# Turning c, loading the seventh weight and filling TensorE's gaps: a different order around the expert products

## The diff under test

The seventh weight is loaded in two halves of 1 MB, with V of round 15 queued between them. Only four of the six groups of c are turned ahead of the products with w2; the fifth is turned behind them, where two repeated products stood, and the sixth behind the fold of the slot outputs, where one stood. The fifth goes through PSUM bank 7. The wait for all of h1z ahead of the products with w2 becomes a wait per pair of experts. The repeated products ahead of the last two w2 weights and between the halves of the last one are gone. GpSimd begins to stage tiles of `cT` after four groups and waits for the rest ahead of tile 3.

```diff
+        def load_half(sp, n, h):
+            w, e = order[n]
+            cols = slice(h * DC * F1 // 2, (h + 1) * DC * F1 // 2)
+            sp.dma_start(slots[slot_of[n]][:, cols], w[e, :, cols]).then_inc(w_loaded[n], 16)
...
+            elif n == RS:
+                pe.wait_ge(w_loaded[n], 16 * 2)
...
+        CT_BANK = (2, 3, 2, 3, 7, 3)
...
             sp.wait_ge(scored, G)
-            load_weight(sp, RS)
+            load_half(sp, RS, 0)
             load_v(G - 1)
+            load_half(sp, RS, 1)
             sp.wait_ge(pv_done, G - 1)
             load_weight(sp, RS + 1)
...
-            pool.wait_ge(ct_out, NG)
+            pool.wait_ge(ct_out, NG - 2)
...
+                    if isinstance(i, int) and i == 3:
+                        pool.wait_ge(ct_out, NG)
                     pool.wait_ge(h_ready, i - 1)
                     stage(i, p)
...
-            pe.wait_ge(c4_ready, 1)
-            for g in range(NG):
+            def turn_c(g):
+
                 wait(pe, ct_out, g - 1)
                 for n in range(4):
-                    last = pe.transpose(psum[:, 2 + g % 2, n * P:(n + 1) * P],
+                    last = pe.transpose(psum[:, CT_BANK[g], n * P:(n + 1) * P],
                                         c4[:, 4 * g + n].rearrange("t a s -> t (a s)"), ident)
                 last.then_inc(ct_turned, 1)
 
-            pe.wait_ge(h1_picked, 4)
+            pe.wait_ge(c4_ready, 1)
+            for g in range(NG - 2):
+                turn_c(g)
+
             for e in range(E):
                 n = E + e
-                if n == 2 * E - 2:
-                    turning(7, 3)
+                if e % 2 == 0:
+                    pe.wait_ge(h1_picked, e // 2 + 1)
                 if n < 2 * E - 1:
                     wait_weight(pe, n)
                 w = weight(n)
                 for c in range(FC1):
                     if n == 2 * E - 1 and c % (FC1 // 2) == 0:
-                        turning(7, 1 + 2 * (c // (FC1 // 2)))
                         pe.wait_ge(w_last[c // (FC1 // 2)], 16)
...
-            turning(7, 2)
+            turn_c(NG - 2)
             pe.wait_ge(y2_out, 1)
-            pe.wait_ge(ct_out, NG)
             for c in range(DC):
                 last = pe.matmul(psum[:, 2, c * NS:(c + 1) * NS], Y2[:, c * P:(c + 1) * P], fold[:, 0:NS], start=True,
                                  stop=True)
             last.then_inc(so_mm, 1)
-            turning(7, 1)
+            turn_c(NG - 1)
             pe.wait_ge(so_out, 1)
...
+            pe.wait_ge(ct_out, NG)
             turning(7, 2)
```

More of the change, by code:

```diff
@@ L428, in _ @@
                 act.wait_ge(ct_turned, g + 1)
-                act.activation(cT[:, g * 4 * P:(g + 1) * 4 * P], psum[:, 2 + g % 2, :], ACT.Copy)\
+                act.activation(cT[:, g * 4 * P:(g + 1) * 4 * P], psum[:, CT_BANK[g], :], ACT.Copy)\
                     .then_inc(ct_out, 1)
```

## The program it belongs to

```python
def _moe_ref(x, phi, w1, w2):          # x (3072, 512), w1 (8, 512, 1024), w2 (8, 1024, 512)
    logits = x @ phi                   # (3072, 32): 8 experts with 4 slots each
    d = softmax(logits, over tokens)   # shortened
    slot_input = (d.T @ x).reshape(E, S_per_e, D)
    for e in range(E):
        h = np.maximum(slot_input[e] @ w1[e], 0.0)
        slot_out[e] = h @ w2[e]
    c = softmax(logits, over slots)    # shortened
    return c @ slot_out.reshape(32, D)
```

## The kernel as it stood

| | |
|---|---|
| time, median of 3 runs | 346.68 us (345.58 to 347.0) |
| profiled execution | 347.12 us, span 345.1 us, mean granted TensorE clock 0.995 |
| busy: PE, DVE, ACT, POOL | 304.4, 183.0, 156.2, 91.6 us |
| DMA | 70.08 MB, mean 203 GB/s; 16 engines busy 98 to 100% in most of the stretch from 98 to 165 us |
| products with w1 (line 859), c turned (879), products with w2 (896) | begin at 123.96, 140.58, 144.29 us |
| the halves of the last weight (line 202) | issued at 148.0 and 148.4 us, landed 10.5 and 12.6 us later |
| repeated products (line 737) from 154 to 163 us | 1.56, 0.70, 1.56 and 1.13 us |

### Profiler output for the unedited kernel

How to read it: one execution, slowest core, us unless ns; L and a number is a source line. 1 busy time by engine, 2 the same in 40 slices (tenths; PEclk the granted TensorE clock), 3 DMA queues, 4 the chain that set the end, 5 groups by cost and what they waited for, 6 DMA issues and landing times.

```text
span 345.1 us, 11307 instructions
## 1 busy us (share of the span) xinstructions
PE 304.4 (88%) x4642; PEld 224.9 (65%) x4642; DVE 183.0 (53%) x296; ACT 156.2 (45%) x264; POOL 91.6 (27%) x229
## 2 busy tenths in 40 slices
PE   0477679888876999999977999999999999999996
PEld 0365567565754543534556888888888888888884
DVE  0357366465651376000597667656756765666540
ACT  1034235445543411400574575565566556655641
POOL 2322444334311000000031324223422332243230
PEclk9999899999999999999999999999999999999999
DMA  7899999999999999999200100100010011001001
GB/s 302 310 311 374 418 390 402 356 391 400 413 362 428 395 365 397 435 416 423 103 0 2 62 30 30 61 30 30 30 61 30 30 46 45 30 30 61 30 32 61
DMA packets 14703, 70.08 MB, mean 203 GB/s; under 512 B 1632, under 2 KB 1760, under 8 KB 13024
## 3 DMA queue, kind: packets, MB, share of 16 engines
q1 hardware_dynamic: 14688, 69.87, 51.6%
HBM read 63.58 MB, written 6.29 MB: 202 GB/s over the span
## 4 chain that ended last, share of the span: by engine, by line
PE 69%; DMA 10%; issue 6%; DVE 6%; ACT 4%; POOL 3%; POOLq 0%; ACTq 0%; DVEq 0%
PE psum L945 37%; DMA qk<-in_qk_dram 10%; PE psum L961 6%; PE psum L896 4%; PE psum L859 4%; PE psum L673 4%; PE psum L926 3%; POOL kW L330 2%; PE psum L762 2%; PE psum L681 2%; PE psum L737 2%; PE psum L715 2%; DVE Wl L607 1%; PE psum L700 1%; ACT e_sb L450 1%
## 5 line engine op out<-in xcount | busy, mean ns | idle before, releaser
L945 PE MATMUL psum<-Wh,utH 128*128 128x512 f32 x192 | 77.0, 401 | 2.7 <-DVE utL L599 2.7
L945 PE MATMUL psum<-Wl,utH 128*128 128x512 f32 x192 | 75.0, 391 | 0.0
L945 PE MATMUL psum<-Wh,utL 128*128 128x512 f32 x192 | 74.8, 389 | 0.0
L599 DVE TENSOR_TENSOR utL<-psum,utH 128x512 fp32r<-128x512 f32 x48 | 33.1, 691 | 52.5 <-ACT utH L466 52.5
L450 ACT ACTIVATE e_sb<-psum,negmax 128x1024 f32<-128x1024 f32 x24 | 26.8, 1116 | 39.1 <-DVE negmax L619 39.1
L945 PEld LDWEIGHTS psum<-Wh,utH 128*128 128x128 f32 x192 | 36.1, 188 | 10.1 <-DVE utL L599 3.5
L945 PEld LDWEIGHTS psum<-Wl,utH 128*128 128x128 f32 x192 | 36.0, 188 | 7.7
L945 PEld LDWEIGHTS psum<-Wh,utL 128*128 128x128 f32 x192 | 36.2, 188 | 6.7
L488 DVE TENSOR_REDUCE nmax<-psum 128x12 f32<-128x768 f32 x16 | 15.3, 958 | 40.2 <-PE psum L673 40.2
L673 PE MATMUL psum<-kW,qk 64*32 64x64 f32 x1536 | 20.3, 244 | 15.1 <-POOL kW L331 8.6
L364 POOL TENSOR_TENSOR st<-ssq,cst 128x1 f32<-128x1 f32 x24 | 4.8, 202 | 103.5 <-ACT junk L470 103.5
(11 more groups left out here) (124 smaller groups left out, 424.9 us busy)
## 6 DMA issues: line engine op xcount, KB each, us to landing
ring<-in_w_dram SPq DMA_DIRECT2D x32, 512.0 KB, 7.4
qk<-in_qk_dram SPq DMA_DIRECT2D x16, 784.0 KB, 6.9
slot<-in_w_dram SPq DMA_DIRECT2D x6, 2048.0 KB, 11.5
v_even<-in_v_dram SPq DMA_DIRECT2D x8, 780.0 KB, 6.6
v_odd<-in_v_dram SPq DMA_DIRECT2D x8, 780.0 KB, 5.9
out_dram<-o_sb SPq DMA_DIRECT2D x24, 256.0 KB, 2.0
w_in<-in_w_in_dram SPq DMA_DIRECT2D x2, 1024.0 KB, 11.0
ring<-in_w_dram SPq DMA_DIRECT2D x1, 2048.0 KB, 14.3
```

The source lines that it names most:

```text
L599: dve.tensor_tensor(utL[:, pp, cs, :].rearrange("p c t -> p (c t)"), psum[:, 4 + half, :], utH[:, pp, cs, :].bitcast(F32).rearrange("p c t ...
L945: last = pe.matmul(psum[:, 6 + p, :], a[:, p, c, :], w[:, c, :], start=(c == 0 and a is utH and w is Wh), stop=(c == FC2 - 1 and w is Wl))
```

## Expected

The DMA queue, not TensorE, was taken to bound this stretch. The terms 1.4 + 0.2 + 0.2 - 0.1 = 1.7 us gave 345.0 us, between 343.6 and 346.6.

## On the chip

The kernel now needs 0.52% less time.

| | before | after |
|---|---|---|
| median (lowest to highest) | 346.94 us (345.58 to 348.67) | 345.01 us (343.61 to 346.29) |
| ratio, 95% interval | | 0.9948 (0.9924 to 0.9972) |
| profiled execution, span | 347.12, 345.1 us | 346.14, 344.1 us |
| mean granted TensorE clock | 0.995 | 0.983 |

The change made the kernel faster by about half a per cent. The profiled execution of after is one of its longer ones: the seventh weight is issued at 99.18 us, against 98.05 us before, and nothing is changed ahead of that point.

The account below looks back on a forecast made before the run.

Parts of the forecast that it names:

- The queue bounds this stretch, not TensorE: At 160 to 162 us the DMA queue still moves 422 GB/s; less TensorE work ahead of w2 brings only about 0.2 us.
- V lands 2.4 us earlier and the stop of 1.99 us goes: V of round 15, with 1 MB less ahead, lands 2.4 us earlier; TensorE's stop at 109.39 us goes, what follows moves 2.0 us.
- Only the hole at 126 to 130 us can be won, 1.4 us: Queue starving at 324 and 266 GB/s, with neighbours about 1.4 us against 420; w2 lands 1.4 us earlier, not 2.0.
- 0.2 us from the repeats that overran the landing: Ahead of the last w2 products: repeated products overran the landing of w2's last half; dropping them brings about 0.2 us.
- 0.2 us from transposes in place of repeats behind the last products, 0.1 us back: Behind w2's products, 1.06 us of repeats become transposes of about 0.6 us, perhaps 0.2 us; the later swap returns 0.1 us.
- The way to slower, a clock that falls without the repeats: TensorE idles ahead of the last weights, its clock falls, products behind run at half speed: about 349 us; slower 0.07.

## Looking back

### Why the prediction was right

The kernel went from 346.94 to 345.01 us (ratio 0.9948, 0.9924 to 0.9972); 345.0 us was forecast. The agreement to 0.01 us is luck: the median of the unchanged kernel lay between 346.54 and 347.6 us from one session to the next. The main cause is that V of the last attention round, with 1 MB instead of 2 MB ahead of it in the DMA queue, lands 6.7 us after its issue instead of 8.9. TensorE's stop of 1.99 us for it goes, and the loads that wait for TensorE to release their buffers start 2 us earlier (25.09 us behind the seventh weight's issue instead of 27.04 for w2 of experts 2 and 3). By the shortfall of GB/s against 425, the queue, which bounds this stretch, so runs short for 1.2 us instead of 2.8 in one execution of each. With this part of the change alone the kernel took 344.98 us against 346.54 (ratio 0.9955, 0.9937 to 0.9973); with the other parts alone, ratio 0.9998 (0.9969 to 1.0027). In the one long execution of these other parts that was traced, the stop for V was 2.29 us and the clock fell behind it, so a small gain from them is not excluded.

- **"The queue bounds this stretch, not TensorE": right.** With 1 MB less to load and TensorE's work unchanged, the changed kernel took 2.6 us less. With the 3.8 us of repeated products put back on TensorE it took no longer (ratio to before 0.9935, 0.9912 to 0.9958).
- **"V lands 2.4 us earlier and the stop of 1.99 us goes": right.** It landed 2.2 us sooner after its issue, and the product with V followed TensorE's work without a stop.
- **"Only the hole at 126 to 130 us can be won, 1.4 us": the sum was about right, partly by luck; its parts were not.** That hole gave 1.25 us. A second hole had been overlooked, at 112 to 116 us, where the queue moved 385 and 360 GB/s because the ninth weight's load waits for the last product with V; it gave 0.81 us. And the split cost 0.51 us right behind the issue, since the queue then holds 1 MB less until the other half is issued. Together 1.54 us, since what was overlooked on either side nearly cancels. The landing of the last half, forecast 1.4 us earlier, came 1.92 us earlier counted from the seventh weight's issue (61.03 instead of 62.95 us); 0.4 us of that the account does not explain. With TensorE held up by 1.83 us behind the last product with V, the later hole came back by half and the first stayed closed, and the ratio to before stayed at 0.9947 (0.9917 to 0.9977). By both holes and the start 1.09 us of the gain were left, inside the measured 0.8 to 2.9 us; by the later hole alone 0.59 us, just outside. With a hold of 3.55 us the ratio was 1.0001 (0.9976 to 1.0027).
- **"0.2 us from the repeats that overran the landing": there in the trace before, not shown by the times.** In that trace the last weight landed at 161.0 us and its products began at 161.26; after, they begin as it lands. With V moved and the repeats left in, the overrun was 0.9 us in one trace, but the medians of the two kernels do not differ by that.
- **"0.2 us from transposes in place of repeats behind the last products, 0.1 us back": not found.** From the start of the last w2 products to the first product with w_in it is 3.40 us before and 3.43 us after. The fold did start 0.18 us sooner behind them, but coming after a wait it took 1.08 us, where it had taken 0.83 us in the chain before.
- **The way to slower, a clock that falls without the repeats: it fell, and cost nothing that could be seen.** The prediction held this unlikely because the stop of 1.99 us had cost no clock; that inference was wrong. In the kernel after, TensorE stood idle for 2.74 us ahead of the last two weights, and the products behind took 4.37 us, where before they took 1.92 + 1.07 = 2.99 us (windows of the kernel after):

```profile
152.64:155.38 2.74, 0.00 (x1) 0.03 (x1) 0.00 (x0) 0.00 (x0) 0.00 (x0) 0.97 0.96 404
155.38:159.75 4.37, 4.36 (x24) 1.00 (x24) 0.00 (x0) 0.00 (x0) 0.00 (x0) 0.63 1.01 420
```

  They ended at 159.75 us, 0.5 us before the last half landed at 160.2 us, so the loss lay inside the wait. The margin is thin. The times agree: with the repeats back the ratio to before was 0.9935 (0.9912 to 0.9958), which cannot be told from 0.9948.

What stays open: whether the order on TensorE is worth anything once V is early. The ratios with it (0.9948) and without it (0.9955) cannot be told apart, and neither can the one with the repeats back (0.9935). Open is also how the gain divides between the two holes: the split is read from one execution of each kernel, and no run closed one hole alone.

### What to carry to other kernels

When one DMA queue is busy through a stretch, a saved wait on an engine is worth what it closes of a hole in the queue, and not its own length. To price it, add up the shortfall of GB/s against the full rate over every window of the stretch, not only the deepest one, and ask for each hole which signal releases the load that came too late. A small transfer that somebody waits for should not stand behind a large one that nobody needs yet; splitting the large one lets it pass, at the price of a shorter queue until the rest is issued. Work taken from an engine that waits for the queue brought nothing that could be measured here, and if that work kept the engine's clock up, the slower products must still end before the last load lands.

### What the hardware showed

- TensorE's granted clock fell behind an idle stretch of 2.74 us in the changed kernel (0.80 at 154 to 156 us, 0.50 at 156 to 158, 1.00 again from 160 us), and behind a stop of 2.29 us with the order on TensorE changed alone (0.50 at 114 to 116 us). It stayed at 1.00 behind the 1.99 us of the kernel before and behind waits of 1.1 to 1.4 us in the kernels with a hold. A granted 0.50 is 1.2 of the 2.4 GHz; a value between 0.50 and 1.00 is the mean of a window. One of these windows of the kernel after:

```profile
156.00:158.00 2.00, 2.00 (x16) 0.53 (x12) 0.00 (x0) 0.00 (x0) 0.00 (x0) 0.50 1.01 422
```

  Ahead of the change, at 33 to 34 us, stops of 2.3 to 3.3 us in seven of the eight kernels were each followed by such a fall, and one of 1.96 us in the kernel with V alone was not. The Trainium skill ("TensorE: Matmul & The Clock Gate", "What's actually happening") names the same two levels, with the lower one as the idle default that activity releases; these traces agree on the levels: their 2 us windows lie between 0.50 and 1.00.
- The queue's full rate was 425 GB/s over the 8 us from 142.74 us of the kernel after; other stretches of 8 us with a full queue moved 408 to 440 GB/s. The Trainium skill ("Perfetto Trace Analysis", "Roofline") gives about 435 GB/s as the bound of one core's 16 DMA engines; the 425 GB/s are 2% below it, the 440 GB/s 1% above.
- A hole in the queue shows in GB/s more than in the DMA share: at 126 to 128 us of the kernel before the engines were busy for 0.96 of the time and moved 324 GB/s.
